# Attention, channel mixing and gated mixing on one core: zero products on TensorE at the start, head 1's codes one step later, four subtractions later

**Trace summary.** The page is one execution under the profiler, slowest core; times in us unless marked ns, Lnnn a source line. Parts: engine busy times, 40 slices in busy tenths (PEclk is TensorE's granted clock), DMA queues, the critical chain, the costliest instruction groups (busy, mean ns, idle before and its releaser), DMA issues.

```text
span 553.5 us, 9334 instructions
## 1 busy us (share of the span) xinstructions
PE 538.2 (97%) x3182; PEld 516.5 (93%) x3182; DVE 354.7 (64%) x611; ACT 320.6 (58%) x680; POOL 282.2 (51%) x266
## 2 busy tenths in 40 slices
PE   4999999999999999899999999999999999999998
PEld 2899999999999999898999999999989998889996
DVE  4799999999999999769597643642123462134440
ACT  4899999999999998655646544443013312224112
POOL 5777889998999899557082000001996540000000
PEclk9999999999999999999999999999999999999999
DMA  6867787888888551123000000000420001100002
GB/s 158 209 148 184 179 208 199 206 199 201 201 206 198 133 116 30 30 54 128 1 1 1 1 0 0 0 0 8 193 76 1 1 1 57 58 1 0 1 19 96
DMA packets 24462, 48.43 MB, mean 88 GB/s; under 512 B 6220, under 2 KB 8676, under 8 KB 24420
## 3 DMA queue, kind: packets, MB, share of 16 engines
q1 hardware_dynamic: 24196, 47.67, 32.9%
q10 hardware_dynamic: 224, 0.22, 0.1%
HBM read 23.84 MB, written 3.19 MB: 49 GB/s over the span
## 4 chain that ended last, share of the span: by engine, by line
PE 90%; DVE 4%; ACT 2%; issue 2%; POOL 1%; DMA 1%; DVEq 0%; ACTq 0%; POOLq 0%
PE st L705 24%; PE turn L705 21%; PE o_ps L696 12%; PE st L668 12%; PE turn L681 11%; PE o_ps L705 6%; DVE k_lo L1128 1%; PE turn L640 1%; PE st L714 1%; PE turn L649 1%; DMA raw<-in_k_t 1%; PE turn L638 1%; DVE shifted L1074 1%; PE turn L641 1%; DVE row_min L1048 0%
## 5 line engine op out<-in xcount | busy, mean ns | idle before, releaser
L1048 DVE TENSOR_REDUCE row_min<-st 128x1 f32<-128x768 f32 x96 | 91.4, 952 | 15.7 <-PE st L668 15.7
L1054 DVE TENSOR_TENSOR turned_lo<-turn,turned_hi 128x384 fp32r<-128x384 f32 x192 | 97.2, 548 | 3.3 <-ACT turned_hi L870 3.3
L870 ACT ACTIVATE turned_hi<-turn 128x384 fp32r<-128x384 f32 x192 | 84.0, 491 | 13.6 <-PE turn L681 11.6
L857 ACT ACTIVATE prob<-st,row_min 128x768 f32<-128x768 f32 x96 | 87.5, 911 | 4.7 <-DVE row_min L1048 4.3
L681 PE MATMUL turn<-ident,prob 128*128 128x128 f32 x576 | 78.7, 272 | 1.3 <-DVE turned_lo L1054 1.3
L696 PE MATMUL o_ps<-turned_hi,v_pair 128*128 128x384 f32 x192 | 72.9, 380 | 1.0 <-DVE o_sb L1063 1.0
L681 PEld LDWEIGHTS turn<-ident,prob 128*128 128x128 f32 x576 | 68.6, 140 | 5.0 <-DVE turned_lo L1054 1.5
L696 PE MATMUL o_ps<-turned_lo,v_pair 128*128 128x384 f32 x192 | 64.6, 336 | 0.0
L527 POOL TENSOR_SCALAR x_hi<-x_t 128x384 fp32r<-128x384 f32 x16 | 9.2, 577 | 103.3 <-PE st L705 92.1
L668 PE MATMUL st<-xk,xq 128*128 128x384 f32 x192 | 51.4, 349 | 2.4 <-ACT xk L909 1.4
L668 PE MATMUL st<-yk,yq 128*128 128x384 f32 x192 | 50.7, 345 | 0.0
(11 more groups left out here) (219 smaller groups left out, 1391.2 us busy)
## 6 DMA issues: line engine op xcount, KB each, us to landing
raw<-in_q_t SPq DMA_DIRECT2D x16, 192.0 KB, 4.4
v_raw<-in_v SPq DMA_DIRECT2D x16, 192.0 KB, 4.4
o_moved<-o_sb SPq DMA_DIRECT2D x16, 192.0 KB, 2.5
recip_b<-recip_rows SPq DMA_DIRECT2D x16, 192.0 KB, 4.6
raw<-in_k_t SPq DMA_DIRECT2D x15, 192.0 KB, 4.4
xk<-part_hi SPq DMA_DIRECT2D x15, 192.0 KB, 3.1
xq<-part_hi SPq DMA_DIRECT2D x15, 192.0 KB, 3.5
yk<-part_hi SPq DMA_DIRECT2D x15, 192.0 KB, 3.8
```

Of the source, the lines that this page charges most:

```text
L857: act.activation(prob[:, g % T, :].rearrange("p (c k) -> p c k", c=2), st[g % 2][:, :, 0:HALF], ACT.Exp, scale=-1.0, bias=row_min[:, t:t + ...
L870: act.activation(turned_hi[:, u % 3, n * HALF:(n + 1) * HALF], turn_bank(2 * u + n)[:, 0:HALF], ACT.Copy).then_inc(hi_done, 1)
L1048: dve.tensor_reduce(row_min[:, g % T:g % T + 1], st[g % 2][:, :, 0:HALF], AX_XY, ALU.min).then_inc(min_done, 1)
L1054: dve.tensor_tensor(turned_lo[:, u % 3, cols], turn_bank(2 * u + n)[:, 0:HALF], turned_hi[:, u % 3, cols].bitcast(F32), ALU.subtract).then ...
```

**Timings so far.**

| | before |
|---|---|
| median of 3 runs | 554.87 us (554.75 to 555.02) |
| profiled execution | 555.35 us |
| its span | 553.5 us |
| TensorE matmul (PE) busy | 538.2 us, 97% |
| VectorE (DVE) busy | 354.7 us, 64% |
| ScalarE (ACT) busy | 320.6 us, 58% |
| GpSimd (POOL) busy | 282.2 us, 51% |
| PE busy from 0 to 20 us | 10.82 us |
| PE busy from 20 to 215 us | 195.00 us |
| PE busy from 215 to 245 us | 27.66 us |
| PE busy from 245 to 400 us | 153.82 us |
| PE busy from 400 us to the end | 150.90 us |

**Reference program.**

```python
def _attn_ref(q, k, v, proj):
    q_bits = (einsum('bhsd,dk->bhsk', q, proj) > 0)      # 6 bits
    k_bits = (einsum('bhsd,dk->bhsk', k, proj) > 0)
    q_bucket, k_bucket = sum(q_bits * 2**arange(6)), sum(k_bits * 2**arange(6))
    scores = where(q_bucket == k_bucket, q @ k.T / sqrt(D), -1e9)
    return softmax(scores) @ v

def _moe_ref(x, mu_k, mu_r, w_k, w_v, w_r):
    x_prev = x moved by one position
    xk = mu_k * x + (1 - mu_k) * x_prev;  xr = mu_r * x + (1 - mu_r) * x_prev
    k = maximum(xk @ w_k, 0)
    return sigmoid(xr @ w_r) * ((k * k) @ w_v)

def _moe2_ref(x, w_in, w_spatial, b_spatial, w_out):
    h = maximum(x @ w_in, 0);  u, v = halves of h
    v_n = (v - mean(v)) / sqrt(var(v) + 1e-6)
    return (u * (w_spatial @ v_n + b_spatial)) @ w_out
```

**Change tried.** TensorE waits for the two `bits` tiles to be set to zero (these two memsets now come first on VectorE) and multiplies `bits[1]` by itself 13 times into the `o_ps` bank, ahead of its first real product. The bit products of head 1, with what ScalarE and VectorE do for them, go from step 0 to step 1; its two code products stay in steps 2 and 3. VectorE's four `xm_lo` subtractions for the first mixed inputs go from steps 92, 94, 96 and 97 to steps 94, 96, 97 and 98; ScalarE's `xm_hi` stay where they are.

```diff
--- before.py
+++ after.py
@@ -25,6 +25,7 @@
 MIX_AHEAD = 13
 VALUE_SLICES = 3
 BEGUN = (3, 2, 2, 2)
+WARM_UP = 13
 
 
 def need(eng, sem, count):
@@ -286,17 +287,23 @@
 
         def code_slots(h):
 
-            return (2, 3) if h < 4 else (3, 5)
+            return (1, 2) if h == 1 else (2, 3) if h < 4 else (3, 5)
 
         def code_step(s):
 
+            if s == 0:
+                return n_heads, 0
             head = 1 + s // 4 if s < 2 * T else s // T + 2
-            first = 4 * (head - 1) if head < 4 else T * (head - 2)
+            first = max(4 * (head - 1), 1) if head < 4 else T * (head - 2)
             return head, s - first
 
         def first_tile(s):
 
             return {TILES - 4: 0, TILES - 2: 1, TILES: 2, TILES + 1: 3}.get(s, KT)
+
+        def first_tile_lower(s):
+
+            return {TILES - 2: 0, TILES: 1, TILES + 1: 2, TILES + 2: 3}.get(s, KT)
 
         def placed_by(h):
 
@@ -713,6 +720,9 @@
                 for n, (a, c) in enumerate(((wa_hi, xm_hi), (wa_hi, xm_lo), (wa_lo, xm_hi))):
                     pe.matmul(banks[g][:, 0:HALF], a[:, cols], c[:, k, :], start=(k == 0 and n == 0), stop=False)
 
+            pe.wait_ge(set_up, 2)
+            for n in range(WARM_UP):
+                pe.matmul(o_ps[:, 0:HALF], bits[1][:, 0:P], bits[1][:, :], start=True, stop=True)
             pe.wait_ge(set_up, SET_UP)
             first_bits()
             first_codes_products()
@@ -999,12 +1009,12 @@
                 ins.then_inc(set_up, 1)
                 n_set[0] += 1
 
+            for n in range(2):
+                done_setup(dve.memset(bits[1 - n][:, :], 0.0))
             done_setup(dve.memset(scale[0:D, :], -SCALE))
             done_setup(dve.memset(scale[D:P, :], 1.0))
             done_setup(dve.memset(sign[0:D, :], -1.0))
             done_setup(dve.memset(sign[D:P, :], 1.0))
-            for n in range(2):
-                done_setup(dve.memset(bits[n][:, :], 0.0))
             done_setup(dve.memset(below_zero[:, :], -2.0 ** -126))
             done_setup(dve.memset(minus_half[:, :], -0.5))
             done_setup(dve.memset(sum_guard[:, :], SOFTMAX_EPS))
@@ -1106,8 +1116,8 @@
                     dve.wait_ge(mu_loaded, 32)
                     dve.tensor_scalar(one_minus_mu[:, :], mu[:, :], -1.0, 1.0, ALU.mult, ALU.add).then_inc(mu_ready, 1)
                     dve.wait_ge(mu_ready, 1)
-                if first_tile(s) < KT:
-                    first_lower(first_tile(s))
+                if first_tile_lower(s) < KT:
+                    first_lower(first_tile_lower(s))
             dve.sem_inc(x2_done, 1)
             for i in range(KT, 2 * KT + 1):
                 if i < 2 * KT:
```

**Estimate beforehand.** The prediction took gapless TensorE from 20 to 215 us as the bound, so time won before or in gaps around 220 us reaches the end: 2.6 + 1.8 = 4.4 us, 554.87 - 4.4 = 550.5 us, range 549.7 to 552.1.

**After the run.** The kernel now needs 0.5% less time.

The changed kernel takes 552.57 us (median of 6 runs, 551.5 to 552.77) against 554.91 us (6 runs, 554.75 to 555.36) for the kernel before on the same chip: 2.3 us less, ratio 0.995, 95% interval 0.994 to 0.996. The gain is clear of the noise and has the forecast sign, but it is about half of the forecast 4.4 us, and the time lies above the range of 549.7 to 552.1 us.

The account below looks back on a forecast made before the run.

Parts of the forecast that it names:

- the forecast 4.4 us: Whole kernel: gain of 2.6 us at the start plus 1.8 us at the end of attention, 554.87 to 550.5 us.
- nothing TensorE soon needs: End of attention: the fourth subtraction, one step later, holds GpSimd's output scaling some 2.4 us longer, without harm to TensorE.
- a way to 555.5 us: Rival: zero products lose the rate, GpSimd paces first heads, delayed scaling collides after 235 us; same 0.05, slower 0.01.
- forecast 2.6 us: Start: head 2's bit products go from 20.95 to 18.35 us, bounded by GpSimd's lower part ending at 18.28 us.
- the full rate from 5.8 us on: Start: after 13 zero products TensorE runs at 2.4 instead of 1.2 GHz; tile 0 finishes some 1.9 us earlier.
- the forecast 11.7 us: Start: tile 0's exponential, which stood behind head 1's bits until 14.91 us, can run at this time.
- took back 1.8 us: End of attention: of TensorE's 2.3 us idle behind VectorE's first subtraction, this much is regained by moving it two steps later.

**Why the prediction was wrong in its size and right in its direction.**

**The measured outcome and its main cause.** The change brings 2.3 us. TensorE's lead was 4.8 us at the end of attention, and 2.3 us of it was given back between 245 and 262 us. The cause of the loss is the fourth of VectorE's four moved subtractions, which stands one step too late, in step 98 instead of 97. It holds back GpSimd's scaling of head 14's output, which then overlaps VectorE's mixing operations. These take 8.87 us instead of 7.61 us, and with that 1.2 us of the lead is gone when TensorE goes on with the value products of channel mixing. Behind that wait its granted clock falls to 0.50, which costs another 1.1 us in this trace. With the fourth subtraction alone put back into step 97 the kernel took 550.77 us against 555.04 us before and kept the whole lead that it had at the end of attention, 4.0 us in its trace. That its gain of 4.27 us is near the forecast 4.4 us is in part luck: the end of attention brought more than forecast and the start less.

**The step that failed.** The prediction said that GpSimd's scaling, some 2.4 us later, held "nothing TensorE soon needs". No wait for this scaling held TensorE up, but the scaling cost time by what it ran beside. VectorE's operations that read two SBUF tensors slow down beside GpSimd's: the same `shifted` took 0.62 us where it began 0.40 us ahead of GpSimd's sum, and 2.16 us where that sum of 1.83 us had begun 0.09 us ahead of it. The trace of the kernel before had the sign: `xm_lo` took 1.72 us beside GpSimd's work, against 0.56 us elsewhere. The prediction used that row to explain the old loss, but did not ask where the same collision would go. It named this collision only as one of three steps on a way to 555.5 us, for which its chances leave 0.06 at most. In the changed kernel the collision came, and it took back 1.2 us by itself and 2.3 us with the fall of the clock. The Trainium skill, "SBUF — State Buffer", section "Who interferes with whom", states that a VectorE instruction with two SBUF inputs contends with a GpSimd instruction that reads SBUF, and that issue order decides who blocks. The two traces agree on both points, with 0.62 us against 2.16 us by which of the two operations began first.

**A term that was missing: the clock at 258 us.** The prediction took the clock for a matter of the first 20 us. In the changed kernel it fell near 258.8 us. Two value products before it were 1.41 us apart from start to start, where 0.17 us is their usual spacing, and two more pairs were 0.71 us apart. The products behind the fall went from 0.17 us to 0.32 us apart. In the kernel before the first of these gaps was 0.40 us. With this short gap the profiled executions had no fall here: not in the kernel before, nor in any kernel that had the fourth subtraction in step 97. With the long gap it came in some executions only: the profiled ones of the changed kernel and of the subtractions alone had it, that of the changed kernel without zero products had not. In the kernel with the subtractions alone, the five runs with a mean clock of 0.997 took 0.9 us more than the five with 1.00. Of the kernels without zero products, those with the short gap had a mean clock of 0.999 or 1.00 in all 31 runs, and those with the long gap had 0.997 in 6 of 15. That the longer gap makes the fall likelier is what these runs bear out; why one execution has it and the next has not stays open, since its position is known for profiled executions alone.

**The start: the right bound, wrong about the rate.** The prediction forecast 2.6 us, from TensorE at full rate up to a bound set by GpSimd, which splits off the lower part that the bit products of head 2 need. Measured are 2.2 us in the trace of the changed kernel. The bound is real: these bit products start 0.06 us after GpSimd's lower part ends. It ended 0.4 us later than forecast. GpSimd's chain began 0.25 us later in this execution, and the rest is two of its operations, of which one took 1.14 us instead of 0.83 us and the next 0.91 us instead of 1.08 us. But "the full rate from 5.8 us on" failed: the clock rose at about 6.2 us and fell back at 9.6 us, when TensorE had been mostly idle from 8.5 us on. The exponential of tile 0 started at 12.76 us and not at the forecast 11.7 us. In the kernel with only the fourth subtraction put back, whose start is the same, the clock fell at 11.1 us, stayed low up to 17.9 us, and the lead was only 1.5 us. With the two idle stretches ahead of tile 0 filled with 12 more zero products the clock stayed at 1.00 in all four runs, where with 13 it did in one of four. The lead was 2.3 us, bounded by GpSimd. The trace of the kernel before flatters all these leads: its products reached the full rate only at 17.1 us, against 14.5 to 16.5 us in three other kernels without zero products, and one of these was 0.4 us ahead at the start with nothing changed there. The Trainium skill, "TensorE: Matmul & The Clock Gate", section "HAM oscillation — how this bites in real kernels", states that waits between bursts of matmuls, where they are long enough, put the clock back to its lower rate, so that the next burst starts slow. The traces agree as far as that: it fell at 9.6 us with these stretches idle and did not fall with them filled.

**Which part of the change gave the start.** Mostly the order of the queues, that is, head 1's bit products one step later. With the zero products alone, 555.32 us against 555.04 us, there was no gain, because TensorE then waits 2.04 us for GpSimd in front of head 1's bits, with the exponential of tile 0 behind them. Without the zero products, but with head 1's bits one step later, the lead at the start is still 1.2 us in the trace. No run moves head 1's bits alone. With them and three of the four subtractions moved the kernel gained 3.62 us, and the trace of that kernel puts 1.3 us of its lead at the start (20.95 - 19.62 us). By the medians the zero products are worth about 0.2 us in the changed kernel (2.34 us gained with them, 2.16 us without) and 0.65 us with the fourth subtraction in step 97, both near what these intervals can resolve.

**The end of attention: the right place, and too small.** The prediction put TensorE's 2.3 us of idle time there down to the first subtraction alone and took back 1.8 us. In the trace of the kernel before this idle time has two parts, 1.29 us behind the first subtraction and 1.05 us behind the second. With the subtractions one step or two later 0.18 us of 2.34 us is left, and the lead grows by 2.5 us. The kernel with the subtractions alone shows the same 2.5 us.

**What to carry to other kernels.**

When an operation is moved away from a full step of an engine, ask also who waits for it and what that engine will then run beside. Here a GpSimd operation that began 0.1 us ahead of a VectorE operation with two SBUF inputs more than tripled its time (0.62 to 2.16 us), and a shift of one step in a release took back 1.9 of 4.3 us. Zero products to raise TensorE's clock brought nothing here as long as another queue was the bound, and the clock that they had raised fell again when TensorE idled. The order of the queues had to change first, and the next bound, GpSimd's splitting, capped the rest. And a lead read from one pair of traces should be held against the medians before it is explained: here it can be half a microsecond off.

**What the hardware showed beyond that.**

The granted clock differs between executions of one program. The changed kernel had mean granted clocks of 1.00, 0.997 and 0.994 in six runs, with 551.5 and 551.95 us at 1.00 and 552.74 to 552.77 us at 0.994, while the kernel before had 0.999 or 1.00 in 27 runs. The changed kernel spreads from 551.5 to 552.8 us, against 551.4 to 551.6 us for the one without zero products and with the fourth subtraction in step 97. The clock is not the only source of spread: the kernel before goes from 554.61 to 555.60 us in 20 runs, all at 0.999 or 1.00.

The printed clock is no proof of the rate at the start. In the kernel before the profile prints 1.00 up to 17 us, while products of 384 columns start 0.32 us apart, as at 1.2 GHz, and 0.17 us apart after that. When this rise comes differs too: near 14.5, 15.3, 16.5 and 17.1 us in four traces of kernels whose first product starts between 5.72 and 5.93 us.
